# Order of a sum, a snapshot, a rounding and two load issues at the turn between two MLP layers

### What does this kernel compute?

```python
for c in range(nc):                                # chunks of 32 tokens, 16 left, 8 right, 8 memory keys
    scores = scale * np.matmul(q_c, k_full.transpose(0, 1, 3, 2))
    scores = scores - np.max(scores, axis=-1, keepdims=True)
    a = np.exp(scores)
    a = a / (np.sum(a, axis=-1, keepdims=True) + 1e-09)
    out[:, :, c_start:c_end] = np.matmul(a, v_full)
x = out.transpose(0, 2, 1, 3).reshape(B * S, H * D)

h = x @ w_in                                       # first MLP: 3072x512 @ 512x2048
x = (h * np.clip(h + 3.0, 0.0, 6.0) / 6.0) @ w_out
h = x @ w_in2                                      # second MLP
out = np.maximum(0.01 * h, h) @ w_out2
```

### What was edited?

On VectorE, in `down(0)`, the two sums behind the last batch's op 5 (`d_summed[12]`, `d_summed[22]`) are issued one step sooner: ahead of the rest of operand op 6 of layer 1 (`low_u`), `make_t` of kind 3 and the rest of weights (chunk 1, ops 1 and 2). On ScalarE, in `up(1)`, the rounding of chunk 1's summed weights moves from step 3 to step 5, and the issues of the raw loads of chunks 2 and 3 from steps 1 and 4 to steps 5 and 6; the snapshot `snap2` of chunk 0 sits in step 5 ahead of them. VectorE's matching operation `low_S(2, 1)` moves from step 4 to step 6. No operation is added or removed.

```diff
@@ scalar, up(m)
-                    if m == 1 and s == 3:
+                    if m == 1 and s == 5:
                         high_S(2, 1)
-                    if m == 1 and s in (1, 4):
-                        load_raw(act, 2, 2 + s // 4)
+                    if m == 1 and s in (5, 6):
+                        load_raw(act, 2, s - 3)
@@ vector, up(m)
-                    if m == 1 and s == 4:
+                    if m == 1 and s == 6:
                         low_S(2, 1)
@@ vector, down(m)
+            def op5_sums(m, b):
+                dve.wait_ge(d_snapped[5], NB * m + b + 1)
+                dve.wait_ge(y_stored[11], 16 * (NB * m + b + 1))
+                d_add(m, b, (d1, d4), BANK_A, d_summed[12])
+                d_add(m, b, (d4, d4), BANK_C, d_summed[22])
+
             def down(m):
                 for n in range(RING, ND + RING + 1):
                     b, op, u = UNITS[n - RING - 1]
+                    if m == 0 and n == ND + 2:
+                        op5_sums(m, NB - 1)
                     if u == UNITS_PER - 1 and n > RING:
                         if op == 1:
                             dve.wait_ge(d_snapped[1], NB * m + b + 1)
                             d_add(m, b, (d1, d1), BANK_D, d_summed[11])
-                        elif op == 5:
-                            dve.wait_ge(d_snapped[5], NB * m + b + 1)
-                            dve.wait_ge(y_stored[11], 16 * (NB * m + b + 1))
-                            d_add(m, b, (d1, d4), BANK_A, d_summed[12])
-                            d_add(m, b, (d4, d4), BANK_C, d_summed[22])
+                        elif op == 5 and not (m == 0 and b == NB - 1):
+                            op5_sums(m, b)
```

### What did one profiled run look like?

How to read it: one execution, slowest core, us unless ns; L and a number is a source line. 1 busy time by engine, 2 the same in 40 slices (tenths; PEclk the granted TensorE clock), 3 DMA queues, 4 the chain that set the end, 5 groups by cost and what they waited for, 6 DMA issues and landing times.

```text
span 1092.0 us, 18778 instructions
## 1 busy us (share of the span) xinstructions
PE 1058.6 (97%) x7104; PEld 1030.8 (94%) x7104; DVE 855.3 (78%) x1307; ACT 538.0 (49%) x898; POOL 117.3 (11%) x134
## 2 busy tenths in 40 slices
PE   6889999999999989999999799999999999999998
PEld 5679999999999989999999799999999999999998
DVE  5799897697698996968687699575698986868593
ACT  2456765565577744444444355243355544444441
POOL 1113200000014410000000251000125100000000
PEclk9999999999999999999999899999999999999999
DMA  8437636536348637161622363434358452525301
GB/s 210 131 90 217 191 126 182 162 125 176 110 156 281 199 138 239 54 205 56 206 75 73 107 209 114 172 116 173 133 192 275 157 188 88 203 87 179 110 29 44
DMA packets 90633, 163.20 MB, mean 149 GB/s; under 512 B 8528, under 2 KB 74064, under 8 KB 90032
## 3 DMA queue, kind: packets, MB, share of 16 engines
q1 hardware_dynamic: 86512, 147.32, 41.2%
q10 hardware_dynamic: 4032, 14.68, 4.1%
HBM read 99.06 MB, written 62.91 MB: 148 GB/s over the span
## 4 chain that ended last, share of the span: by engine, by line
PE 82%; DVE 12%; issue 2%; DMA 2%; ACT 1%; SPq 0%; ACTq 0%; DVEq 0%
PE ps L609 38%; PE ps L544 36%; PE ps L481 3%; PE ps L504 2%; PE ps L493 2%; DVE o_lo L904 2%; DVE g L942 1%; DVE s L935 1%; DMA first_qk<-in_qk_t 1%; DVE w_lo L873 1%; DVE o_lo L898 1%; DMA G<-g_dram 1%; DVE w_lo L868 1%; DVE G L912 1%; DVE G L914 0%
## 5 line engine op out<-in xcount | busy, mean ns | idle before, releaser
L544 PE MATMUL ps<-o_hi,w_hi 128*128 128x384 f32 x896 | 308.0, 344 | 10.1 <-DVE o_lo L898 3.5
L609 PE MATMUL ps<-o_hi,w_hi 128*128 128x384 f32 x896 | 300.6, 336 | 4.3 <-issue 2.3
L544 PE MATMUL ps<-o_hi,w_lo 128*128 128x384 f32 x896 | 302.7, 338 | 0.0
L544 PE MATMUL ps<-o_lo,w_hi 128*128 128x384 f32 x896 | 302.3, 337 | 0.0
L609 PE MATMUL ps<-o_hi,w_lo 128*128 128x384 f32 x896 | 300.0, 335 | 0.0
L609 PE MATMUL ps<-o_lo,w_hi 128*128 128x384 f32 x896 | 300.0, 335 | 0.0
L697 ACT CAST o_hi<-G 128x768 fp32r<-128x768 f32 x224 | 186.2, 837 | 218.3 <-PE ps L609 172.0
L904 DVE TENSOR_TENSOR o_lo<-G,o_hi 128x768 fp32r<-128x768 f32 x224 | 213.3, 967 | 98.1 <-ACT o_hi L697 97.9
L544 PEld LDWEIGHTS ps<-o_hi,w_hi 128*128 128x128 f32 x896 | 169.9, 190 | 17.5 <-issue 8.5
L609 PEld LDWEIGHTS ps<-o_hi,w_hi 128*128 128x128 f32 x896 | 168.7, 188 | 5.8 <-DVE o_lo L904 3.0
L544 PEld LDWEIGHTS ps<-o_lo,w_hi 128*128 128x128 f32 x896 | 170.3, 190 | 0.0
(11 more groups left out here) (61 smaller groups left out, 1034.8 us busy)
## 6 DMA issues: line engine op xcount, KB each, us to landing
g_dram<-g SPq DMA_DIRECT2D x256, 192.0 KB, 2.0
G<-g_dram SPq DMA_DIRECT2D x128, 384.0 KB, 4.5
qk<-in_qk_t SPq DMA_DIRECT2D x42, 330.0 KB
w_raw<-in_w_down ACTq DMA_DIRECT2D x16, 512.0 KB, 5.2
v_win<-in_v_w SPq DMA_DIRECT2D x42, 192.0 KB, 4.2
w_raw<-in_w_up ACTq DMA_DIRECT2D x12, 512.0 KB, 4.1
x<-d SPq DMA_DIRECT2D x16, 384.0 KB, 2.4
x<-x SPq DMA_DIRECT2D x4, 1536.0 KB, 7.3
```

Source lines behind the costliest of these rows:

```text
L544: last = nc.tensor.matmul(ps[:, u_bank(J, op), 0:TH], wt, ot, start=(n == 0 and op in (1, 2, 5)), stop=(n == 5), skip_group_check=True)
L609: last = nc.tensor.matmul(ps[:, banks.start + e, 0:TH], wt, ot, start=(fresh and c == 0 and i == 0), stop=(c == CH - 1 and i == 2), skip_g ...
```

### How long did it take before?

| | |
|---|---|
| median of 3 runs | 1092.34 us (1091.82 to 1094.39) |
| the profiled execution | 1093.76 us, its span 1092.0 us |
| TensorE (PE) busy | 1058.6 us, 97% of the span |
| VectorE (DVE) busy | 855.3 us, 78% |
| ScalarE (ACT) busy | 538.0 us, 49% |
| GpSimd (POOL) busy | 117.3 us, 11% |
| DMA | 163.20 MB, 149 GB/s mean |
| slice 23 of 40 (600.6 to 627.9 us, the turn of layers) | PE 7 tenths busy, granted clock 8 tenths |

### What did the forecast say?

The prediction took TensorE as the bound at the turn of layers, standing still twice: 4.8 us from the first stop plus 1.5 us from the second made 6.3 us of 1092.3, so 1086.0 us, range 1084.3 to 1088.4.

### What happened to the run time?

About level: a run takes 0.47% less time than it did.

| | before | changed kernel |
|---|---|---|
| median, runs beside each other | 1093.31 us (4 runs) | 1088.07 us (4 runs, 1087.89 to 1088.25) |
| ratio | 1 | 0.9953, 95% interval 0.9936 to 0.9970 |
| span of the profiled execution | 1092.0 us | 1086.1 us |
| TensorE busy | 1058.6 us | 1052.4 us |

5.2 us less, or 0.47%. The 6.2 us less of TensorE's busy time (for the same 7104 matmuls) are not a reading of the turn: 3.8 us of them lie in the first 200 us of the span (181.4 us busy before, 177.6 after), where the change has no part, and a second profile of the changed kernel has 1057.3 us busy in a span of 1086.2.

A forecast was written before the change was run, and what follows sets the result against it.

The forecast's parts named there:

- the first stop: Last output sums gate layer 1's first product; TensorE's 2.96 us wait and slow clock behind it go: 4.8 us.
- the second term: TensorE's 2.90 us wait for ScalarE's snapshot, behind a rounding and two load issues; putting it first brings 1.5 us.
- The mechanism: Snapshot ready about 1 us before TensorE asks; loads no earlier, so TensorE waits about 2.2 us three products on.
- one new wait: TensorE stands about 2.2 us for the next snapshot, behind a rounding of the loaded weights.
- half of the stretch at the lower clock: Slow stretch behind the second wait: if it stays, 0.7 us gained, if not 2.5 us; 1.5 us taken.
- the second stop: TensorE's 2.90 us wait at the turn of layers for ScalarE's snapshot; its change was to bring 1.5 us.
- The rest of the span: Behind the turn TensorE is busy nearly without a break, so the gain should reach the end.
- The feared case: Late chunk 1 rounding, delayed loads: over 4 us new waits, another slow stretch; 1090.3 us; within 0.3% 0.07.

### Why was the prediction right, and where it was too high?

The prediction was 6.3 us less, as 4.8 us from the first stop and 1.5 us from the second, to 1086.0 us in a range of 1084.3 to 1088.4. Measured were 1088.07 us against 1093.31, so 5.2 us less, and in two further comparisons 4.3 us (1087.87 against 1092.15) and 5.1 us (1088.04 against 1093.17). The direction and the range held; the gain was 1 to 2 us smaller, nearly all of it in the second term.

**The main cause of the gain is the first stop.** TensorE stood 2.96 us ahead of the first product of layer 1, because VectorE took three operations (a rounding rest, a subtraction, another rest, 2.4 us) ahead of the output sum that frees the PSUM bank, although the sum's inputs were ready. With only VectorE's two sums put ahead, and ScalarE's order as before, the kernel took 1088.15 us against 1092.15, ratio 0.9956 (0.9944 to 0.9968), within 0.3 us of the whole change beside it (1087.87). From the snapshot that the sums need to the end of the down part, TensorE needed 15.14 us before, and 10.50 to 10.54 us in every trace that had the sums ahead.

**The forecast of 4.8 us for it was right, measured 4.6 us, and it is more than the wait.** Behind the stop TensorE's granted clock was 0.5 for about 3 us, the lower of its two levels (1.2 GHz in place of 2.4), and 12 matmuls took 3.13 us against 2.09 us after. With the sums put only half as far ahead a wait of 1.49 us was left and, in the one trace taken, no stretch at the lower clock: the same section took 12.11 us, 3.03 us less than before for 1.47 us less wait. So about 1.6 us of the 4.6 are clock.

**The second term was mis-sized, 1.5 us forecast and almost nothing measured.** It gave 0.3 us where the whole change is set beside VectorE's part alone, and with ScalarE's reordering alone the kernel took 1092.42 us against 1092.15 over 11 runs, ratio 0.9999 (0.9990 to 1.0008). The mechanism was seen rightly: the snapshot becomes early, the raw load is no earlier, and TensorE meets the wait three products on, for 2.0 to 2.4 us (2.2 forecast). What the sum left out:

- It priced one new wait; there are two or three. The sum of block 11 comes 0.41 us late, since it stands behind the third output sum and two weight rests on VectorE, and in the one trace without a stretch at the lower clock another sum some 9 us later costs 0.43 us. One wait of 2.90 us became waits of 2.45, 2.83 and 2.86 us together.
- Each stop costs about 0.25 us beyond the wait that is listed: behind the 0.41 us wait TensorE's next two matmuls start 0.75 and 0.25 us after the one ahead, where 0.173 us each is the pace, so 0.65 us are lost. The wait of 1.99 us cost 2.24 us, and that of 2.90 us paid the same 0.25 once. Two or three waits are dearer than one of the same sum.
- The term counted half of the stretch at the lower clock as won. It is there in two of three traces of the changed kernel, behind waits of 2.04 and 2.45 us, and not in the third, behind 1.99 us. From the end of the down part to the snapshot of chunk 8 the changed kernel took 58.02 us without that stretch and 58.72 and 59.12 with it, against 58.91 before (with it): +0.9, +0.2 and -0.2 us. The forecast had 2.5 us without the stretch and 0.7 with it, so both cases were too high. With it, 0.45 us less wait minus 0.25 us for the second stop make the 0.2 us of one trace. And the stretch cost 0.65 us here, not 1.8 (58.72 - 58.02 and 59.12 - 58.02, less the 0.05 and 0.46 us by which the long wait was longer): where it is absent, the wait of 0.43 us and its 0.25 us come instead.

**What bounds the second stop is VectorE's late release of the raw weights' buffer, not the snapshot's place.** The load is issued when VectorE has freed that buffer, 3.73 us after the end of the down part; the rounding that needs it starts 4.0 to 4.5 us later, and a snapshot follows. With the two load issues put back ahead of the first snapshot, the kernel took 1088.28 us against 1087.87: now that snapshot waits for the release (2.38 us for TensorE), and the next one, behind the landing, costs 0.40 us more. Putting VectorE's third output sum ahead of the rounding rest that it had to wait for anyway moved the load's issue 0.86 us forward and let the sum of block 11 come in time; that kernel took 1085.88 us against 1088.04 for the changed one beside it, 7.3 us under the kernel before (ratio 0.9933, 0.9920 to 0.9945). In its trace the long wait is 1.57 us, the one of 0.41 us is gone, and no stretch at the lower clock follows. Further reordering of ScalarE's and VectorE's lists on top gave 1085.62 and 1086.32 us, no more.

**The rest of the span gave nothing.** From the snapshot of chunk 8 to the end before took 416.0 us (1092.0 - 676.01) and the changed kernel 415.5 us (1086.1 - 670.63), other traces of it 415.7 and 415.8. The feared case, new waits of over 4 us and no gain, did not come.

### What carries over to other kernels?

Look at the operation that ends a stop of the bounding engine, and at what its engine did between the time its inputs were ready and its start; operations in that gap are candidates to stand behind it, and the price is the wait plus what the clock does behind it. If an engine idles for an operand while another operation in its list is ready, put that one first: as far as it fits the gap it costs nothing (here a sum of 0.94 us; the operation behind it started 0.07 us later against the end of the down part). Where two waits hang on the same late event (here the release of a buffer, and the load of 4 us that is issued behind it), changing which of them comes first only moves the wait; bring the event forward.

### What did the runs show of the hardware that was not expected?

**The lower clock does not follow from the length of the wait alone.** Granted clocks of TensorE behind waits at this turn: 0.5 for about 3 us (5.4 us in one trace) behind 2.90 and 2.96 us (before), 2.89 us (twice, where only the sums moved), 2.04 and 2.45 us (changed kernel); not lowered behind 1.49, 1.57, 1.99, 2.06 and 2.38 us, nor behind 3.30 us, where one more copy had lengthened the wait. Behind the same wait of 2.96 us the stretch was short in one kernel (12 matmuls in 3.13 us, with the products around them 1.8 us lost) and longer in the one with only ScalarE's order changed (3.84 us; 1.2 us more lost in all).

Nor does the fall stand at a fixed time behind the wait. In the kernel before, TensorE was at work again from 606.96 and 623.12 on, and its matmuls became slow 0.6 and 1.5 us later (0.52 us each in place of 0.34):

```profile
607.60 0.52 PE L544 MATMUL ps<-o_hi,w_hi 128*128 128x384 f32 x1
624.58 0.52 PE L544 MATMUL ps<-o_hi,w_lo 128*128 128x384 f32 x1
```

With only the sums moved, the first matmul behind the wait of 2.89 us was slow already (0.66 us).

The windows of two executions of the changed kernel, the first without the stretch, the second with it (width, busy of PE, granted clock, DMA share, GB/s):

```profile
620.00:622.00 2.00, 0.51 (x3) 1.00 1.07 383
622.00:624.00 2.00, 2.00 (x14) 1.00 1.01 424
```

```profile
620.00:622.00 2.00, 0.68 (x2) 0.83 1.15 457
622.00:624.00 2.00, 2.00 (x7) 0.50 0.95 406
```

14 matmuls in 2 us against 7. The Trainium skill, in "TensorE: Matmul & The Clock Gate", Part 1, says that the monitor which sets this clock runs free and does not reset when a kernel starts, so that the point of a transition varies from run to run. The traces agree with that: the same program met the lower clock in two of three profiled executions. The table of the same page under "Why this matters for your kernels" gives long idle gaps between bursts of matmuls as what lowers the clock mid-kernel. Here a wait of 2.04 us was followed by it and one of 3.30 us was not, and the measurement decides: the length alone does not settle it.

**Some of VectorE's operations are slower while GpSimd works, and others are not.** The rest of an operand (128x768) took 0.95 to 0.96 us with GpSimd idle and 1.37 and 1.52 us while GpSimd summed weights, one of whose sums took 1.46 us in place of 0.74. VectorE's and GpSimd's timelines of the changed kernel:

```profile
611.43 1.37 DVE L898 TENSOR_TENSOR o_lo<-x,o_hi 128x768 fp32r<-128x768 f32 x1 [1.02 <-ACT o_hi L685]
613.51 1.52 DVE L898 TENSOR_TENSOR o_lo<-x,o_hi 128x768 fp32r<-128x768 f32 x1 [0.71 <-ACT o_hi L685]
614.96 0.94 DVE L1001 TENSOR_TENSOR d<-d,ps 128x768 f32<-128x768 f32 x1
```

```profile
611.25 0.74 POOL L464 TENSOR_TENSOR w_sum<-w_raw 128x256 f32<-128x256 f32 x1
611.94 1.46 POOL L466 TENSOR_TENSOR w_sum<-w_sum,w_raw 128x256 f32<-128x256 f32 x1
613.48 0.74 POOL L469 TENSOR_TENSOR w_sum<-w_raw,w_sum 128x256 f32<-128x256 f32 x1
```

The 1.52 us lie on the way from the end of the down part to the raw load's issue. The Trainium skill, in "SBUF — State Buffer", "SBUF: two separate sides", says that a VectorE operation with two SBUF inputs and a GpSimd operation that reads SBUF exclude each other for a whole instruction; the overlapping rows agree with that. An output sum, which has one input in PSUM, was not slowed: with the third sum put ahead it took 0.94 us beside a GpSimd sum that ran on until 612.46.

```profile
611.77 0.94 DVE L1001 TENSOR_TENSOR d<-d,ps 128x768 f32<-128x768 f32 x1
```

```profile
611.00 1.46 POOL L466 TENSOR_TENSOR w_sum<-w_sum,w_raw 128x256 f32<-128x256 f32 x1
```

No run here took GpSimd's work out of that stretch, so what it costs the kernel was not measured.
